# Cluster scores of clustered attention returned to token order by transposes, with the sum on VectorE, in a fused attention + mixture-of-experts + feed-forward kernel

### Which function is being tuned?

```python
batch, n_heads, seq, head_dim = (2, 8, 768, 64); n_clusters = 16
q_n = q / (norm(q) + 1e-6);  k_n = k / (norm(k) + 1e-6);  c_n = centroids / (norm(centroids) + 1e-6)
q_assign = argmax(einsum('bhsd,hcd->bhsc', q_n, c_n), axis=-1)      # nearest of 16 centroids
k_assign = argmax(einsum('bhsd,hcd->bhsc', k_n, c_n), axis=-1)
mask = q_assign[:, :, :, None] == k_assign[:, :, None, :]
scores = where(mask, scale * q @ k^T, -1e9)
attn = softmax(scores) @ v
x = attn in rows of 1536 tokens x 512
x = top-1 mixture of experts(x)       # 8 experts, 512 -> 1024 -> 512, with an output gate
out = piecewise activation(x @ w_in) @ w_out                        # 512 -> 2048 -> 512
```

### Which lines change?

The three matmuls by `fold` become three plain transposes by the identity, which write all 384 columns of the bank instead of 192. The two parts lie side by side there, and a new VectorE reduction `sum_scores` adds them pairwise into a new SBUF tile `cs`. `highest_score` and `best_clusters` read `cs` instead of PSUM, and they shift by one in `cl_done`, which now has five steps a head. The bank is free for the next transposes once the sum is taken, one step earlier in VectorE's order than before. In the pipelined heads the sum and the highest score stand together between the two low parts of step 5. The constant `fold` goes, and with it its addition and a wait at the start.

```diff
-CL_PH = 4
+CL_PH = 5
@@
-    fold = place("fold", [P, 4, NC], F32, small)
+    cs = place("cs", [P, 2 * QT, NC], F32, small)
@@
-        cs_ps = ps[:, 7, 0:GW].rearrange("p (t n) -> p t n", n=P)[:, :, 0:4 * NC]\
-            .rearrange("p t (a c) -> p t a c", c=NC)
+        cs_ps = ps[:, 7, 0:GW].rearrange("p (a s c) -> p a s c", s=2, c=NC)
@@
-                pool.wait_ge(cl_done, CL_PH * h + 2)
+                pool.wait_ge(cl_done, CL_PH * h + 3)
@@
-            by_copy = ident[:].rearrange("p (i s c) -> p i s c", s=2, c=NC)
-            dve.tensor_tensor(fold[:], by_copy[:, :, 0], by_copy[:, :, 1], ALU.add).then_inc(const_dve, 1)
@@
-            def by_tile(ap):
-                return ap.rearrange("p (t a) c -> p t a c", a=4)
+            def sum_scores(h):
+                dve.wait_ge(cs_done, h + 1)
+                dve.tensor_reduce(cs[:], cs_ps.rearrange("p a s c -> p a c s"), AX.X, ALU.add).then_inc(cl_done, 1)
 
             def highest_score(h):
-                dve.wait_ge(cs_done, h + 1)
-                dve.tensor_reduce(cmax[:].rearrange("p (t a) -> p t a", a=4), cs_ps, AX.X, ALU.max)\
-                    .then_inc(cl_done, 1)
+                dve.wait_ge(cl_done, CL_PH * h + 1)
+                dve.tensor_reduce(cmax[:], cs[:], AX.X, ALU.max).then_inc(cl_done, 1)
 
             def best_clusters(h):
-                dve.wait_ge(cl_done, CL_PH * h + 1)
-                dve.tensor_tensor(by_tile(ceq[:]), cs_ps,
-                                  by_tile(cmax[:].unsqueeze(2).broadcast_to([P, 2 * QT, NC])),
+                dve.wait_ge(cl_done, CL_PH * h + 2)
+                dve.tensor_tensor(ceq[:], cs[:], cmax[:].unsqueeze(2).broadcast_to([P, 2 * QT, NC]),
                                   ALU.is_ge).then_inc(cl_done, 1)
@@
-                for step in (highest_score, best_clusters, highest_label, one_hot):
+                for step in (sum_scores, highest_score, best_clusters, highest_label, one_hot):
@@
-                        if s == 5 and ahead >= 2:
-                            (highest_score, best_clusters)[t](h + 2)
+                        if s == 5 and ahead >= 2 and t == 0:
+                            sum_scores(h + 2)
+                            highest_score(h + 2)
+                        elif s == 5 and ahead >= 2:
+                            best_clusters(h + 2)
@@
             def cluster_rows(h):
                 pe.wait_ge(ct_copied, h + 1)
-                if isinstance(h, int) and h == 0:
-                    pe.wait_ge(const_dve, 2)
                 for t in range(HALF):
-                    last = mm(x_ps[:, t * P:t * P + 4 * NC], ct_sb[:, t * P:(t + 1) * P],
-                              fold[:].rearrange("p i c -> p (i c)"), start=True, stop=True)
+                    last = tr(x_ps[:, t * P:(t + 1) * P], ct_sb[:, t * P:(t + 1) * P], ident[:])
                 last.then_inc(cs_done, 1)
@@
-                        operands(h + 2, 0, (cl_done, CL_PH * (h + 1) + 2))
+                        operands(h + 2, 0, (cl_done, CL_PH * (h + 1) + 1))
```

More of the change, by code:

```diff
@@ L846, in one_hot @@
             def one_hot(h):
-                dve.wait_ge(cl_done, CL_PH * h + 3)
+                dve.wait_ge(cl_done, CL_PH * h + 4)
                 dve.tensor_tensor(onehot[:].rearrange("p t (a r) -> p t a r", a=4)[:, :, :, 0:NC],
@@ L932, in _ @@
                 rowmax(0, c)
+            sum_scores(1)
             highest_score(1)
@@ L1252, in outputs_back @@
                 if first:
-                    pe.wait_ge(const_dve, 3)
+                    pe.wait_ge(const_dve, 2)
                 for c in range(HALF):
```

### What does the profiler show before the change?

The page is one execution under the profiler, slowest core; times in us unless marked ns, Lnnn a source line. Parts: engine busy times, 40 slices in busy tenths (PEclk is TensorE's granted clock), DMA queues, the critical chain, the costliest instruction groups (busy, mean ns, idle before and its releaser), DMA issues.

```text
span 848.1 us, 13736 instructions
## 1 busy us (share of the span) xinstructions
PE 806.5 (95%) x4370; PEld 677.9 (80%) x4371; DVE 434.6 (51%) x765; ACT 398.1 (47%) x787; POOL 348.4 (41%) x343
## 2 busy tenths in 40 slices
PE   7999999999999966999999999999999999999994
PEld 4788888888888845888888888877888888888883
DVE  4777777777777885222212212235445444554542
ACT  4888888888888836332222223222223322332222
POOL 6335554355542107878857857774000100010001
PEclk9999999999999987999999999999999999999998
DMA  4334423323210227599959859674000100010001
GB/s 107 107 113 153 112 96 96 105 75 99 77 46 19 75 95 261 210 329 353 309 198 320 274 198 348 247 257 139 2 1 1 49 1 1 0 50 1 1 0 50
DMA packets 45428, 105.43 MB, mean 124 GB/s; under 512 B 5200, under 2 KB 12880, under 8 KB 44368
## 3 DMA queue, kind: packets, MB, share of 16 engines
q1 hardware_dynamic: 29584, 60.92, 22.2%
q0 software_dynamic: 15808, 44.04, 15.6%
HBM read 92.37 MB, written 6.29 MB: 116 GB/s over the span
## 4 chain that ended last, share of the span: by engine, by line
PE 83%; ACT 8%; issue 5%; DVE 3%; POOL 1%; ACTq 0%; DVEq 0%; POOLq 0%
PE ps L1473 15%; PE ps L1460 15%; PE ps L1420 12%; PE ps L1400 12%; PE ps L1227 6%; PE ps L1213 3%; PE ps L1243 3%; PE ps L1214 3%; PE ps L1241 3%; ACT qk_t L592 2%; PE ps L1168 2%; PE ps L1410 2%; ACT prob L603 2%; ACT p_t L629 2%; PE ps L1255 2%
## 5 line engine op out<-in xcount | busy, mean ns | idle before, releaser
L394 POOL TENSOR_TENSOR weights<-raw_w,weights 128x2048 fp32r<-128x2048 f32 x34 | 157.2, 4626 | 49.6 <-DMA weights<-in_moe_w 35.0
L1473 PE MATMUL ps<-weights,g_t 128*128 128x512 f32 x576 | 141.2, 394 | 2.5 <-DVE g_t L1134 2.5
L1460 PE MATMUL ps<-y_t,weights 128*128 128x512 f32 x576 | 139.3, 391 | 0.0
L1473 PEld LDWEIGHTS ps<-weights,g_t 128*128 128x128 f32 x576 | 107.3, 188 | 27.3 <-DVE g_t L1134 4.2
L1460 PEld LDWEIGHTS ps<-y_t,weights 128*128 128x128 f32 x576 | 108.1, 188 | 23.8
L907 DVE TENSOR_TENSOR p_t<-ps,p_t 128x384 fp32r<-128x384 f32 x192 | 99.1, 552 | 44.2 <-ACT p_t L629 42.5
L1400 PE MATMUL ps<-weights,x_t 128*128 x456 | 111.2, 400 | 1.7 <-DVE x_t L1067 1.7
L1420 PE MATMUL ps<-weights,h_t 128*128 x456 | 109.4, 396 | 1.7 <-issue 1.7
L565 POOL DMA_INDIRECT out<-y_sb,order_u x12 | 11.8, 979 | 240.7 <-ACT y_sb L776 238.9
L760 ACT ACTIVATE ps<-g_a,half 128x512 f32<-128x512 f32 x48 | 33.4, 695 | 149.1 <-DVE g_b L1129 149.1
L1400 PEld LDWEIGHTS ps<-weights,x_t 128*128 128x128 f32 x456 | 85.3, 191 | 20.1 <-issue 2.3
(11 more groups left out here) (176 smaller groups left out, 1073.9 us busy)
## 6 DMA issues: line engine op xcount, KB each, us to landing
raw_w<-in_moe_w SPq DMA_DIRECT2D x32, 1024.0 KB, 5.9
weights<-in_moe_w POOLq DMA_DIRECT2D x28, 1024.0 KB, 9.2
qk_t<-qk_t SPq DMA_DIRECT2D x32, 192.0 KB, 2.6
raw_w<-in_moe_w_in SPq DMA_DIRECT2D x4, 1024.0 KB, 6.0
weights<-in_moe_w_in POOLq DMA_DIRECT2D x4, 1024.0 KB, 8.5
raw_w<-in_moe_w_out SPq DMA_DIRECT2D x4, 1024.0 KB, 7.7
weights<-in_moe_w_out POOLq DMA_DIRECT2D x4, 1024.0 KB, 12.3
raw<-in_q SPq DMA_DIRECT2D x16, 192.0 KB, 3.2
```

The lines of the kernel that those rows point to most:

```text
L394: pool.tensor_tensor(weights[:, unit % 2, 1, c * CHUNK:(c + 1) * CHUNK], low_chunk(unit, c), high_chunk(unit, c).bitcast(F32), ALU.subtrac ...
L1460: last = mm(ps[:, 4 + n % 2, :], wi[:, a, k, f * P:(f + 1) * P], y_ts[g % 2][:, b, k, :], start=(k == 0 and j == 0), stop=(k == KC - 1 and ...
L1473: last = mm(ps[:, t, :], g_t[:, n % 2, a, t * P:(t + 1) * P], wo[:, b, f, :], start=(f == 0 and j == 0), stop=(f == FC2 - 1 and j == 2))
```

### How fast was the old version?

| what | value |
|---|---|
| time, median of 3 runs | 850.79 us (850.01 to 850.82) |
| the profiled execution | 850.05 us, its span 848.1 us |
| TensorE, busy share of the span | 95% |
| VectorE, ScalarE, GpSimd | 51%, 47%, 41% |
| from 100 to 300 us (attention, 200 us): TensorE, VectorE, ScalarE, GpSimd busy | 194.9, 152.1, 169.2, 86.1 us |
| granted clock in that stretch, as a share of full speed | 1.00 |

### Faster or slower?

Run time stayed within half a per cent, down by 0.16%.

| | before | after |
|---|---|---|
| median of 20 runs each | 850.56 us (849.59 to 851.32) | 849.35 us (848.25 to 849.90) |
| ratio after / before | | 0.9984, 95% interval 0.9977 to 0.9991 |
| span of the profiled execution | 848.1 us | 847.6 us |
| head to head, from cluster transposes to cluster transposes, steady part | 18.09 us | 17.93 us |
| last work of the attention on TensorE starts at | 309.59 us | 307.94 us |

The change makes the kernel faster by 1.2 us, a ratio of 0.9984. The interval excludes that nothing changed, but the gain is only about a third of the 3.4 us that the forecast of 847.4 us stood for. "Cluster transposes" means the three transposes of the changed kernel and, in the kernel before, the products by `fold` in their place.

The account below looks back on a forecast made before the run. Each attention head was taken as bound by TensorE, then by ScalarE from the step 0 transposes on. Saving 4.0 us over 15 heads, less 0.3 at the start, gave 847.1, taken as 847.4 us for lost slack; range 844.6 to 850.9.

Parts of the forecast that it names:

- The saving on TensorE: In each attention head, three plain transposes replace six fold instructions: 0.88 us becomes 0.49, so about 0.39 us go.
- The cost of the sum on VectorE: In each attention head, the added VectorE reduction of 384 elements takes an estimated 0.56 us.
- The stall that it makes: Step 0 transposes: the second low part ends about 151.48 instead of 150.92, stalling the second three by about 0.2 us.
- How much of the stall is felt: ScalarE, busy with its first copy, feels about 0.1 us of the stall, leaving nearly 0.27 us gained a head.
- The slack of the later steps: Later low parts and one-hot rows lose most of their slack, so 847.4 us is taken instead of 847.1.
- The serial start: At the serial start the sum costs more than the transposes save, paying back about 0.3 us.
- The sum: Total over the attention: 4.0 us for 15 heads, less the start's payback, gives 850.8 - 3.7 = 847.1 us.
- After the attention: What follows the attention should only shift; no separate gain or loss was counted.

### Why the prediction had the direction right and the size too large

**The main cause.** The forecast was 847.4 us, 3.4 us less than before; the change gave 849.35 us against 850.56, 1.2 us less. The change replaces three products by transposes and adds a sum on VectorE. It saves 0.39 us of TensorE's time a head and gives 0.23 us of it back at once, since its sum and its highest score stand in VectorE's queue ahead of the second low part of the probabilities, for which TensorE's next transposes wait. A head takes 17.93 us instead of 18.09. With both low parts moved ahead of the sum, and nothing else changed, a head takes 17.70 us and the kernel 845.48 us, a ratio to the kernel before of 0.9943 against the change's 0.9984. Leaving the sum out altogether gives the same 17.70 us a head, and 845.25 us. So with the low parts first the sum costs nothing in a pipelined head.

**The saving on TensorE: right.** It was put at 0.39 us a head, from the busy time of six instructions against three. Measured by the starts, the next work began 0.31 us after the cluster transposes instead of 0.70 us, and the kernel without the sum shortens its head by exactly 0.39 us, so all of it can reach the end. That the forecast hit the number exactly is in part luck: by busy time the two rows are 0.88 and 0.55 us, only 0.33 us apart. The Trainium skill, TensorE: Matmul & The Clock Gate, in its section Terms, says that on this chip a load of weights or a matmul has a transpose mode that is "4× faster for FP32". Here the same three blocks of 128 x 128 took 48 instructions as transposes and 96 as float32 products by the identity, of equal length, and 0.31 us against 0.69 us to the next work: a bit over twice as fast, and the measurement decides.

**The cost of the sum on VectorE: right.** The sum takes 384 elements to 192. It was estimated at 0.56 us, from reductions of 192 and 768 elements. It took 0.547 us. The Trainium skill, VectorE: DVE Perf Modes, section Rules for kernel authors, expects `tensor_reduce` to run at the base rate and advises to restructure one on a hot path. The trace agrees as far as it goes: 192 elements more than in the maximum of 0.357 us cost 0.190 us, 1 ns each. What paid here was to restructure the order around it.

**The stall that it makes: right in place and size.** VectorE takes the low part of the probabilities in two halves, and the sum stands ahead of the second. The prediction saw that this second low part would hold back the second three of TensorE's next six transposes by about 0.2 us; from the start of the six to the next work it is 0.88 us instead of 0.65, so 0.23 us.

**How much of the stall is felt: the step that failed.** It was said that from these transposes on ScalarE is the limit, that, busy with its first copy meanwhile, it would feel only about 0.1 us, and that the head would keep 0.27 us. It kept 0.16: the whole 0.23 us counts. The reasoning stopped at ScalarE's next instructions. Those indeed hide a part: of the 0.39 us saved, the exponential (`prob`) keeps 0.29, as it starts 3.63 us after the cluster transposes (152.53 - 148.90) instead of 3.92 (153.09 - 149.17). But the next copy of ScalarE, that of the outputs (`o_t`), waits for products that TensorE does after the stalled transposes. The timelines of the kernel before, ScalarE and then the last of those products on TensorE:

```profile
153.09 0.92 ACT L603 ACTIVATE prob<-ps,nmax 128x768 f32<-128x768 f32 x1
153.87 0.22 ACT L603 ACTIVATION_READ_ACCUMULATOR prob<-ps,nmax 128x1 f32 x1
154.02 0.49 ACT L612 ACTIVATE o_t<-ps 128x384 f32<-128x384 f32 x1
```

```profile
153.57 0.34 PE L1243 MATMUL ps<-p_t,v_s 128*128 128x384 f32 x1
```

The timelines after the change, in the same head:

```profile
152.53 0.91 ACT L602 ACTIVATE prob<-ps,nmax 128x768 f32<-128x768 f32 x1
153.32 0.21 ACT L602 ACTIVATION_READ_ACCUMULATOR prob<-ps,nmax 128x1 f32 x1
153.60 0.49 ACT L611 ACTIVATE o_t<-ps 128x384 f32<-128x384 f32 x1
154.11 0.97 ACT L591 ACTIVATE qk_t<-ps 16x384 fp32r<-16x384 f32 x2
```

```profile
153.14 0.34 PE L1240 MATMUL ps<-p_t,v_s 128*128 128x384 f32 x1
```

The copy of the outputs starts at 153.60, 0.46 us after the start of the last of those products (153.14). In the kernel before it was 0.45 us (153.57 to 154.02), with the low parts first 0.45 us (151.17 to 151.62), and in all six kernels it is 0.45 or 0.46 us. From the start of ScalarE's own instruction before it, the time is not constant: 0.15 us before, 0.28 after, 0.14 with the low parts first. So it is TensorE, through its products, that sets when this copy and the one-hot copies behind it start, and a stall of TensorE ahead of them passes on in full. From the cluster transposes to the work that waits for the last one-hot copy it is 8.30 us before, 8.14 us after, and 7.90 us with the low parts first.

**The slack of the later steps: too careful.** The forecast took 0.3 us off for the later low parts and the one-hot rows. In the changed kernel the head is 0.39 - 0.23 = 0.16 us shorter, so nothing is left that they could have cost. With the low parts first the one-hot rows come late and the next transposes have a gap, and the head is still as short as without the sum.

**The serial start: right that it gives back, too low.** Heads 0 and 1 are made ready one after the other, before the pipeline runs, and 0.3 us were set aside for them. The first and third matmuls that bring scores back, before and then after the change:

```profile
12.11 0.88 PE L1188 MATMUL ps<-fold,ct_sb 128*128 128x64 f32 x6
40.75 0.88 PE L1188 MATMUL ps<-fold,ct_sb 128*128 128x64 f32 x6
```

```profile
11.66 0.55 PE L1186 MATMUL ps<-ident,ct_sb 128*128 128x128 f32 x3
40.82 0.55 PE L1186 MATMUL ps<-ident,ct_sb 128*128 128x128 f32 x3
```

From the one to the other it is 28.64 us before and 29.16 us after, so the start gives back 0.52 us. It is 29.13 us with the low parts first and 29.13 us with the sum taken twice, which have the same serial start. Without the sum it is 28.07 us, so there the transposes save 0.57 us and the sum costs 1.09.

The first of these matmuls came 0.45 us earlier after the change, and the change is not shown to be the cause: kernels with the same code up to there differ by as much. TensorE's first 11 products, on a tile of ones, took 4.88 us before:

```profile
3.00 4.88 PE L1149 MATMUL ps<-ones 128*128 128x512 bf16 x11 [3.00 <-POOL const_f L380]
```

and 4.24 us after:

```profile
3.00 4.24 PE L1149 MATMUL ps<-ones 128*128 128x512 bf16 x11 [3.00 <-POOL const_f L379]
```

The changed kernel and the one without the sum (4.17 us) began the first such matmuls at 11.66 and 11.62 us; the three others that start from the changed kernel, with 4.87 or 4.88 us, at 11.86 to 12.16 us, like the kernel before.

**The sum.** The forecast counted 15 heads of 0.27 us, but only 14 heads (2 to 15) have this work in the pipeline. 14 times 0.16 us are 2.2 us, and 0.5 go at the start, which leaves about 1.7. From the first cluster transposes to the last work of the attention it is 1.20 us less than before, as much as the medians gained. In the profiled execution three single delays, of 0.28, 0.19 and 0.19 us, fell between 74 and 98 us: two on TensorE ahead of its products, one on VectorE ahead of a second low part. Three heads there took 18.20, 18.11 and 18.14 us, and all later ones 17.9. With the low parts first no head there is longer than 17.71 us, and without the sum there are two longer ones as well, 18.25 and 17.96 us; where these delays come from, and whether other executions have them, was not settled.

**After the attention: not only a shift in the profiled execution.** The prediction let the rest move along unchanged. In the profiled executions the last work of the attention started 1.65 us earlier, 0.45 of it the head start at the beginning, the first products of the experts 1.69 us earlier (324.52 against 326.21), and the end of the span came only 0.5 us earlier. The windows of both profiles show where (stretch, length, busy us of PE, PEld, DVE, ACT and POOL with their counts, granted clock, DMA share, GB/s); before:

```profile
328.00:330.00 2.00, 2.00 (x7) 1.55 (x6) 1.83 (x6) 0.00 (x0) 1.39 (x3) 0.64 1.02 318
330.00:332.00 2.00, 2.00 (x13) 1.64 (x12) 1.99 (x1) 0.93 (x2) 2.00 (x1) 1.00 0.98 354
```

and after:

```profile
328.00:330.00 2.00, 2.00 (x6) 1.41 (x5) 1.97 (x2) 0.00 (x0) 1.84 (x1) 0.50 0.96 328
330.00:332.00 2.00, 2.00 (x10) 1.78 (x10) 0.81 (x2) 1.71 (x3) 1.70 (x2) 0.82 1.03 400
```

The granted clock is 0.50, so 1.2 GHz, from the routing of the tokens to the experts on, in which TensorE has little to do (1.35 us busy from 309 to 313 us before). It is back at 2.4 GHz by 329.4 us before and by 330.7 us after, although the work began earlier: the first 12 products of the experts took 5.48 us instead of 4.51. So about 1 us of the lead was lost there in this execution. Over the six profiled executions the slow stretch lasted 17.1 us four times and 20.5 us twice, in the changed kernel and in the one with the sum taken twice. But with a stretch of 17.1 us the same 12 products took anything from 4.51 to 5.32 us, since it also counts when they begin. As each kernel was profiled once, it is not shown that the change causes the longer stretch, nor that the medians lost anything here: their gain of 1.2 us is what the attention alone gave.

### What carries over to other kernels?

Before adding work to an engine that is "only" 76% busy (41.1 of 54 us on VectorE from 131 to 185 us before, 42.3 after), look at what stands behind the new instructions in its queue, and who waits for that; an engine's idle time elsewhere does not help. Put added work behind the output that another engine needs first: here the same instructions in another order are worth 3.5 us (ratios to the kernel before of 0.9943 and 0.9984). And follow a stall through all the hand-overs up to the one that sets the stage's length, since a slack found at the next instruction may be gone at the second.

### What did the runs show of the hardware?

- A transpose of a float32 block of 128 x 128 costs one instruction of 273 ns, and three of them delay the next work by 0.31 us; a float32 product of the same block by the identity costs two of 275 ns, and three such products delay it by 0.69 us. With a moving operand of 64 columns (the product by fold) the delay was 0.70 us, so half the columns saved nothing.
- A reduction over pairs out of PSUM, with the pair 16 elements apart, costs what its number of elements says (384 elements, 0.547 us), and 0.46 us in the queue where the next instruction does not depend on it.
- The stretch at the lower TensorE clock after the attention was 17.1 or 20.5 us long in the six profiled executions. The first 12 products of the experts, which run into its end, took 4.51 to 5.32 us in those with 17.1 us and 5.48 us in the changed kernel with 20.5 us.
- In the changed kernel and the four made from it, which have the same code up to there, TensorE's first 11 products took 4.17 or 4.24 us in two of the profiled executions and 4.87 or 4.88 us in three. So times counted from the start of a span differed by up to half a microsecond (11.66 against 12.16 us) without a cause in the code.
